# First stage of a four-image kernel: the next group's attention steps moved to later slots

## What was changed

The table of the first stage alone gets other slots; those of the other stages stay. Numbers in the code count from 0. Project stays in slot 0; turn goes from 1 to 2, attend from 3 to 4, back from 4 to 6, and mix from 5 to 7. The order in which the three shared PSUM banks are used is made from the same table and follows.

```diff
 USUAL = Attention(0, 1, 3, 4, 7)
-ALONE = Attention(0, 1, 3, 4, 5)
+ALONE = Attention(0, 2, 4, 6, 7)
```

## The program it belongs to

```python
q_p, k_p = phi(q), phi(k)                      # 64 features per head, 4 heads of 32
kv, z = einsum(k_p, v), sum(k_p)               # over all tokens
x = einsum(q_p, kv) / (einsum(q_p, z) + 1e-6)  # 1088 x 128

xk = mu_k * x + (1 - mu_k) * x_prev            # x_prev: x shifted by a token
xr = mu_r * x + (1 - mu_r) * x_prev
x = sigmoid(xr @ w_r) * (maximum(xk @ w_k, 0) ** 2 @ w_v)      # d_ff 1024

h = maximum(x @ w_in, 0); u, v = h[:, :512], h[:, 512:]
v_n = (v - mean(v)) / sqrt(var(v) + 1e-6)
out = (u * (w_spatial @ v_n + b_spatial)) @ w_out              # w_spatial 1088 x 1088
```

## The kernel as it stood

| what | value |
|---|---|
| profiled execution, its own time | 501.13 us |
| its span | 499.4 us |
| TensorE matmuls busy | 473.3 us (95%) |
| VectorE busy | 267.7 us (54%) |
| ScalarE busy | 244.0 us (49%) |
| TensorE's granted clock, mean | 0.998 of full speed |

### Its profile

The page is one execution under the profiler, slowest core; times in us unless marked ns, Lnnn a source line. Parts: engine busy times, 40 slices in busy tenths (PEclk is TensorE's granted clock), DMA queues, the critical chain, the costliest instruction groups (busy, mean ns, idle before and its releaser), DMA issues.

```text
span 499.4 us, 8022 instructions
## 1 busy us (share of the span) xinstructions
PE 473.3 (95%) x2784; PEld 439.0 (88%) x2784; DVE 267.7 (54%) x567; ACT 244.0 (49%) x529; POOL 52.5 (11%) x97
## 2 busy tenths in 40 slices
PE   8999988999999998999999999899999999999996
PEld 8755757979999997888999998797899998899996
DVE  4366788785253346976354434878435434843221
ACT  2396588873334235876233433887333333532221
POOL 5300002330000000430000000233000000420000
PEclk9999999999999999999999999999999999999999
DMA  8960001002001000102000000000000000000000
GB/s 255 391 159 18 1 17 58 2 2 62 2 0 33 1 18 26 45 1 62 0 0 25 7 0 16 27 1 0 2 0 17 2 16 14 0 1 1 17 17 13
DMA packets 12284, 16.57 MB, mean 33 GB/s; under 512 B 1184, under 2 KB 10272, under 8 KB 12256
## 3 DMA queue, kind: packets, MB, share of 16 engines
q1 hardware_dynamic: 10656, 10.89, 7.2%
q0 software_dynamic: 1456, 5.30, 3.2%
q10 hardware_dynamic: 144, 0.00, 0.0%
HBM read 13.96 MB, written 2.23 MB: 32 GB/s over the span
## 4 chain that ended last, share of the span: by engine, by line
PE 82%; DVE 9%; ACT 5%; issue 4%; DVEq 0%; POOL 0%; ACTq 0%; POOLq 0%
PE bank L1064 22%; PE bank L1066 20%; PE bank L1065 20%; PE bank L1139 3%; PE bank L1103 3%; PE bank L1071 2%; PE bank L1176 2%; PE bank L1236 2%; PE bank L1235 2%; PE bank L1126 1%; PE bank L1157 1%; PE bank L1089 1%; ACT k L606 1%; DVE qp L818 1%; PE bank L1114 1%
## 5 line engine op out<-in xcount | busy, mean ns | idle before, releaser
L1064 PE MATMUL bank<-ws_hi,vn_hi 128*128 128x384 f32 (+1 forms) x384 | 127.7, 332 | 6.2 <-DVE vn_lo L941 4.8
L1066 PE MATMUL bank<-ws_hi,vn_lo 128*128 128x384 f32 (+1 forms) x384 | 126.1, 328 | 0.0
L1065 PE MATMUL bank<-ws_lo,vn_hi 128*128 128x384 f32 (+1 forms) x384 | 126.1, 328 | 0.0
L1064 PEld LDWEIGHTS bank<-ws_hi,vn_hi 128*128 128x128 f32 x384 | 72.1, 188 | 10.1 <-DVE vn_lo L941 7.4
L1065 PEld LDWEIGHTS bank<-ws_lo,vn_hi 128*128 128x128 f32 x384 | 72.2, 188 | 0.6
L1066 PEld LDWEIGHTS bank<-ws_hi,vn_lo 128*128 128x128 f32 x384 | 72.1, 188 | 0.0
L606 ACT ACTIVATE k<-bank 128x384 f32<-128x384 f32 (+1 forms) x96 | 45.2, 470 | 44.9 <-PE bank L1066 32.9
L642 ACT ACTIVATE u<-bank 128x384 f32<-128x384 f32 (+1 forms) x48 | 22.8, 474 | 75.2 <-PE bank L1066 75.0
L499 POOL TENSOR_TENSOR rstd<-mv,scalars 128x1 f32<-128x1 f32 x36 | 16.6, 460 | 383.0 <-DVE mv L927 383.0
L515 ACT ACTIVATE gt_hi<-gt 128x384 fp32r<-128x384 f32 (+1 forms) x48 | 24.3, 506 | 59.2 <-PE bank L1066 42.9
L957 DVE TENSOR_TENSOR gt_lo<-gt,gt_hi 128x384 fp32r<-128x384 f32 (+1 forms) x48 | 25.6, 533 | 48.3 <-ACT gt_hi L515 48.3
(11 more groups left out here) (129 smaller groups left out, 910.9 us busy)
## 6 DMA issues: line engine op xcount, KB each, us to landing
ws<-wsT POOLq DMA_DIRECT2D x8, 544.0 KB, 9.0
kraw<-kT SPq DMA_DIRECT2D x4, 544.0 KB, 4.4
vraw<-vx SPq DMA_DIRECT2D x4, 528.0 KB, 4.4
qraw<-qT SPq DMA_DIRECT2D x8, 192.0 KB, 2.8
outT<-ob SPq DMA_DIRECT2D x8, 192.0 KB, 1.9
qraw<-qT SPq DMA_DIRECT2D x4, 160.0 KB, 2.3
outT<-ob SPq DMA_DIRECT2D x4, 160.0 KB, 1.8
raw_half<-wsT POOLq DMA_DIRECT2D x2, 272.0 KB, 15.8
```

The source lines that it names most:

```text
L1064: mm(dst, w[0], x[0], start=start, stop=False)
L1065: mm(dst, w[0], x[1], start=False, stop=False)
L1066: return mm(dst, w[1], x[0], start=False, stop=stop)
```

## Expected

The prediction took TensorE (busy 95%) to bound the whole kernel, stopping in the first stage where the next group's attention chain wasn't ready. It summed 0.9 us gained and 0.3 given back to 0.6 net: 500.6 us, range 499.0 to 501.9.

## Measured

The edit hardly moved the run time (-0.47%).

| | before | after |
|---|---|---|
| median of 13 runs | 502.75 us | 499.65 us |
| lowest | 501.16 us | 498.98 us |
| profiled execution, its own time | 501.13 us | 499.27 us |
| its span | 499.4 us | 497.5 us |

The ratio is 0.9953, with a 95% interval of 0.9940 to 0.9965, so the kernel is 0.47% or 2.4 us faster, and 1.8 to 3.0 us by the interval. The times of before lie in two clusters, 501.2 to 501.8 and 502.8 to 504.2 us, and its profile is of the lower one. The two profiled executions differ by 1.9 us. Nearly all of that lies in the first stage: the next stage's first projection starts at 75.25 us before and at 73.40 us after, 1.85 us sooner.

What follows compares the result with a forecast made beforehand.

Steps and rivals of the forecast that it cites:

- the kind that was given 0.24: Whole kernel: the case that the change makes it faster by over 0.3%, chance 0.24.
- the gain ahead of the channel output in the second group: Start of the second group: 0.9 us of TensorE's 1.22 us wait before the transposes of qp counted as won.
- In the first group the gain is lost where ScalarE waits for w_out: First group: TensorE's 1.03 us wait counted as lost, as ScalarE waits for w_out until 29.75 us, with little idle time after.
- Of the second wait of 1.22 us, 0.9 us is won, since VectorE must still make qp and a low part: Start of the second group: VectorE makes both before the channel output, so 0.9 us of TensorE's 1.22 us counts.
- Mix falls into VectorE's chain and costs 1.0 us, the third turn's 0.55 us and the bias split come back, 0.3 us worse in sum: From the third kv product: mix between two low parts costs about 1.0 us; with the stage's end, 0.3 us worse in sum.
- At the end mix leaves the place ahead of a square, but its high and low parts come in a row: Stage's end: a 1.20 us TensorE stop is relieved, but the next stage's first projection waits for mix's parts (0.52, 0.56 us).
- The strongest way to the other side, 503.2 us, has nothing won in the gaps: First stage: mix delays VectorE by its whole 1.0 us, closing parts add 1.1 us, no gap gains: 503.2 us.

## Review

### Why the prediction was right in range and short in size

The main cause of the gain is turn alone. TensorE takes its work in order, and with the transposes of qp a slot later, an up and a down projection, ready long before, run while VectorE still makes qp. With only turn moved the kernel took 0.9944 of before (0.9922 to 0.9966), and the full change took 0.9953 (0.9940 to 0.9965). Attend, back and mix added nothing that the times can tell. The times of the kernel before lie in two clusters, 501.2 to 501.8 and 502.8 to 504.2 us. Against the lower one the gain is about 1.9 us, which is the schedule's; the rest of the 2.4 us by the ratio is that fewer executions of after are of a longer kind.

The forecast was 500.6 us, with a change of less than 0.3% as the likeliest case (0.62), in a range of 499.0 to 501.9; the median is 499.65 us, and the change of 0.47% is of the kind that was given 0.24. The direction and the mechanism were right, and the size was short: 0.6 us forecast, 2.4 us by the ratio and 1.9 us between the profiled executions. That the number fell in the range is in part luck. The forecast started from 501.17 us, the median of 3 executions, while that of 13 is 502.75 us, and counted from 501.17 the range holds gains of up to 2.2 us. The term that was mis-sized is the gain ahead of the channel output in the second group: 0.9 us forecast, 2.26 us in the trace.

1. **"In the first group the gain is lost where ScalarE waits for w_out": this step failed.** The wait for qp before the first transposes shrank from 1.03 to 0.39 us, and the 0.64 us were all kept. With turn alone the second transposes started 0.62 us earlier behind the first up projection, though ScalarE's wait for w_out had grown from 0.68 to 1.29 us. Moving that split later in the kernel before, so that the wait was gone, brought nothing (ratio 1.0006, the next stage at 55.62 us against 55.61), for ScalarE then waited 0.48 and 0.80 us for TensorE at its next two operations. The forecast took ScalarE, with little idle time in that stretch, for a full engine. It wasn't: the wait for w_out stood in time that ScalarE would otherwise have spent waiting for TensorE. The Trainium skill, "PSUM — Partial Sum Buffer", section "Engine vs sequencer instructions", says that ScalarE's queue is strictly first in, first out. The trace agrees that what stands behind w_out starts only after it (29.75 us, and the next ReLU 30.29 us), but it also shows that being delayed in the list is not the same as being late.

2. **"Of the second wait of 1.22 us, 0.9 us is won, since VectorE must still make qp and a low part": right.** From the second transposes to the channel output behind them it was 2.09 us, and 1.11 us with turn alone, 0.98 won. The full change won more here; where from is said behind this list.

3. **"Mix falls into VectorE's chain and costs 1.0 us, the third turn's 0.55 us and the bias split come back, 0.3 us worse in sum": nearly.** The parts are there: the third group's first up projection waits 0.48 us for mix, and the low part of the bias now runs ahead of the attend (64.78 us, before 68.89). With the new table in the second group alone, 0.60 of 0.96 us was gone by the end of the stage; the third turn gave 0.50 us. In the full change the stretch from the channel output in the second group to the end of the stage took 34.04 us against 34.18, so it is 0.1 us better, not 0.3 worse. With turn alone it took 33.67 us: leaving mix where it was saves 0.4 us here.

4. **"At the end mix leaves the place ahead of a square, but its high and low parts come in a row": right in kind.** The wait of 1.20 us at that square (it stands in the timeline at 72.88 us, and not in the chain that the forecast cites) became 0.66, and the one at the next stage's first projection 1.59 in place of 0.49. The whole stretch behind the channel output in the third group got 0.25 us shorter, the same as with the third group's slots moved alone (0.26).

5. **"The strongest way to the other side, 503.2 us, has nothing won in the gaps": it did not come.** The late mix did make new waits, 0.96 and 0.48 us for xk and 1.59 us for its low part, but the gaps were worth 2.1 us (turn alone), and moving the later steps also took waits away.

How the forecast's 0.9 us became 2.26, by the traces: 0.64 us is the first wait, counted as lost; 0.98 us is the second; and 0.66 us came by the later attend, back and mix, for which the forecast had no term in that place. In the full change TensorE no longer waits 0.51 us for x_tok in the first group, and mix, which stood ahead of VectorE's first low part of the spatial weights, stands behind it. ScalarE starts its first split of the spatial weights 10.87 us behind the first up projection, against 11.91 us with turn alone, and VectorE its products qp 16.97 us behind it, against 17.63. An absent wait for w_out doesn't explain it: with turn moved and w_out's split later as well, these products start at 17.62 us. The channel output in the second group follows 0.66 us sooner. Some 0.4 us of this is given back later in the stage, and the times of the two kernels can't be told apart.

How far those 0.66 us depend on w_out stays open. In the profiled execution of the full change w_out had landed at 26.1 us, so ScalarE had no wait. In the kernel with only the first group's slots moved, w_out came at 29.2 us, ScalarE waited 1.22 us, and the first split of the spatial weights, VectorE's low part of it and mix each started 0.5 us later than in the full change (mix 13.81 against 13.31 us behind the first up projection); TensorE waited 1.43 us for mix, against 0.96 us. By these rows a late w_out reaches TensorE when mix is last in the group, and it doesn't with turn alone. No run tried the full change with w_out out of the way.

### What to carry to other kernels

When an engine that takes its work in order waits for a result, first try to move only the step that waits, until other work covers the wait. Here one number of five gave the whole gain that the times can tell, and TensorE's listed waits in the stage sum to 4.8 us with the later steps moved or not. Only one slot more was tried for the turn. Before a gain is written off because another engine waits for a load, see what that engine does right behind the wait; if it then waits for the first engine, the load may have stood in slack, and moving it out of the way shows whether it did. Where the part ahead of a stage varies by 0.9 us between executions (19.53 to 20.45 us here), count from the stage's own first operation and not from the span's start. Where the times of one kernel lie in two clusters, compare like with like before a gain is put down to the schedule.

### What the runs showed of the hardware

TensorE's clock fell for a short time in the middle of a busy kernel, in one of the eight profiled executions. With only the first group's slots moved, TensorE was busy 1.25 of 2.0 us and then 0.32 of 1.0 us, with an idle stretch of 1.43 us, at a granted clock of 1.00 (the 2.4 GHz level). It was then busy without a break; from 36 to 37 us the mean clock was 0.73, from 37 to 39 us it was 0.50, the level of 1.2 GHz, and it was 1.00 again at 40 us. Six transposes took 1.70 us in place of 1.21. The Trainium skill, "TensorE: Matmul & The Clock Gate", section "Part 1: The HAM clock gate", says that a monitor sets the clock of an idle or busy TensorE to one of these two levels by how busy it has been recently; the trace agrees on the levels, with 1.00 and 0.50. That idle time alone doesn't decide it here: the kernel before had an idle time of 1.22 us ahead of the second transposes and, with w_out's split later, 1.77 us, and their profiled executions show no fall before TensorE's last matmul.

The longer executions had a lower clock. In the two sessions of the experiments, 28 executions of before have their mean clock on record: the 12 of 501.0 to 501.8 us have 0.997 to 1.000, and the 16 of 502.85 us and more have 0.984 to 0.997. The fall at the very end of the span, when TensorE is done or nearly so, alone takes up to 0.003 of the mean (0.997 in a profiled execution of 498.0 us with no other fall), so the two groups can touch at 0.997. Where in the span the clock of the longer executions fell is not shown, since none of them was kept as a trace.

How often they come goes with the wait before the second transposes. Where that wait was 1.07 us or more, the longer kind is 7 of 13 and 16 of 28 (before), 9 of 12 (w_out's split later) and 3 of 6 (new table in the third group alone). Where it was at most 0.36 us, it is 2 of 13 (the full change, over 501 us, and a third of 500.22 us with a clock of 0.995), 1 of 6 (turn alone), 0 of 6 (w_out later and turn) and 0 of 6 (new table in the second group alone). With the first group's slots moved alone, which has the wait of 1.43 us a little earlier, it is 4 of 6. So the change seems to make the fall rarer as well, which would be the rest of the 2.4 us. The counts fit this; that this wait is the cause is not shown.

The landing of one load differed by more than what was being measured: w_out, issued at 11.3 to 12.4 us, landed 13.5 to 18.5 us later, in eight profiled executions in which nothing ahead of the load differed.
